# A dense up product as seven block products, on 768 tokens at a time

## The edit

The dense up product is done by Strassen's scheme (in its form with 15 sums). The 512 x 256 weights of two blocks of F, block f and block f + 4 of the expert's eight, are halved both ways into four blocks A; the 768 tokens of a third of the batch are a matrix x (512 x 768), halved into four blocks B of 256 x 384. Seven products of such blocks replace eight. The sums on the weight side are GpSimd's (`w1_sums`), those on the x side are too (once for 768 tokens, used by all 16 units of that third), and the seven sums behind the products are VectorE's, four of them written back into PSUM.

A unit is one such pair of blocks of F for 768 tokens: 3 thirds x 4 experts x 4 pairs = 48 units. Weights come in units of 1 MB, one load each, two units deep; ScalarE now makes the rounded parts. The down product of a unit is 6 blocks of 128 tokens, 6 matmuls of 512 columns each, in banks 4 to 6. All 48 units are written out, without hardware loops. x of the first third is turned while the last three top-1 tiles run (`turn_first`, 24 transposes); that of the later thirds is loaded again and turned during units (`turn_parts`, 12 rounds of 4). The output sums have ten slots of 128 rows, stored as each third ends.

```diff
 TOK = N // P
+SUPERS = 3
+BLOCKS = TOK // SUPERS
+HALF_T = BLOCKS * P // 2
+KC = DC // 2
+FB = F // P // 2
+PER_SUPER = E2 * FB
+UNITS = SUPERS * PER_SUPER
...
+            def load_unit(u):
+                if u < 2:
+                    sp.wait_ge(split_done, E1 * CHUNKS - 1 + u)
+                else:
+                    sp.wait_ge(w2_ready, u - 1)
+                sp.dma_start(raw[:, u % 2, :], weights[:, unit_at(u):unit_at(u) + UNIT]).then_inc(raw_in[u % 2], 16)
...
+            def w1_sums(u):
+                a21, a11, a12, a22 = w1_parts(u)
+                for k, (to, x, y, op) in enumerate(((a22, a21, a22, ALU.add), (a21, a11, a21, ALU.subtract),
+                                                    (a11, a22, a11, ALU.subtract), (a12, a12, a11, ALU.subtract))):
+                    pool.wait_ge(w_sums, SUMS * u + k + 1)
+                    g.tensor_tensor(to, x, y, op).then_inc(w_sums, 1)
...
+            t1, t2, t4 = x0_t12[:, 0], x0_t12[:, 1], x0_t4[:]
+            g.tensor_tensor(t1, b12, b11, ALU.subtract).then_inc(x0_sums, 1)
+            pool.wait_ge(x0_sums, 1)
+            g.tensor_tensor(t2, b22, t1, ALU.subtract).then_inc(x0_sums, 1)
+            g.tensor_tensor(b12, b22, b12, ALU.subtract).then_inc(x0_sums, 1)
+            pool.wait_ge(x0_sums, 2)
+            g.tensor_tensor(t4, b21, t2, ALU.subtract).then_inc(x0_sums, 1)
...
+            for u in range(-1, UNITS - 1):
+                if u >= 0:
+                    pool.wait_ge(w2_hi, u + 1)
+                    w2_low(u + 1)
+                if u + 2 < UNITS:
+                    pool.wait_ge(wa_hi, u + 2)
+                    w1_blocks_low(u + 2)
+                    w1_sums(u + 2)
+                    pool.wait_ge(ws_hi, u + 2)
+                    w1_sums_low(u + 2)
...
+            def w2_high(u):
+                act.wait_ge(raw_in[u % 2], raw_loads(u))
+                if u >= 2:
+                    act.wait_ge(y2_ready, BLOCKS * (u - 1))
+                a.copy(W2h[u % 2][:].rearrange("p f x -> p (f x)"), raw[:, u % 2, 4 * KC * P:UNIT]).then_inc(w2_hi, 1)
...
+            def copy_first(u):
+                act.wait_ge(prod, PRODUCTS * u + 1)
+                if u > 0:
+                    act.wait_ge(mixed, MIXES * (u - 1) + 5)
+                a.copy(p1_sb[:], ps[:, 0, 0:HALF_T]).then_inc(first_copied, 1)
+            def high(u):
+                if u >= 2:
+                    act.wait_ge(y2_ready, BLOCKS * (u - 1))
+                for k, (bank, f, half) in enumerate(((2, 1, 1), (0, 0, 0), (1, 0, 1), (3, 1, 0))):
+                    act.wait_ge(mixed, MIXES * u + 4 + k)
+                    a.activation(Hh[u % 2][:, f, half * HALF_T:(half + 1) * HALF_T], ps[:, bank, 0:HALF_T],
+                                 ACT.Relu).then_inc(h2_hi, 1)
...
+            for u in range(UNITS - 1):
+                w2_high(u + 1)
+                copy_first(u + 1)
+                if u + 2 < UNITS:
+                    w1_blocks_high(u + 2)
+                high(u + 1)
+                n = round_due(u)
+                if n is not None:
+                n = part_due(u, BLOCKS_SPLIT_AT)
+                if n is not None:
...
+            def products(u):
+                a_, b_, c_, d_ = (ps[:, i, 0:HALF_T] for i in range(4))
+                if u > 0:
+                    dve.wait_ge(mixed, MIXES * u)
+                dve.wait_ge(first_copied, u + 1)
+                dve.wait_ge(prod, PRODUCTS * u + 2)
+                v.tensor_tensor(u2_sb[:], b_, p1_sb[:], ALU.add).then_inc(mixed, 1)
+                dve.wait_ge(mixed, MIXES * u + 1)
+                dve.wait_ge(prod, PRODUCTS * u + 3)
+                v.tensor_tensor(u4_sb[:], c_, u2_sb[:], ALU.add).then_inc(mixed, 1)
+                dve.wait_ge(prod, PRODUCTS * u + 4)
+                v.tensor_tensor(u3_sb[:], d_, u2_sb[:], ALU.add).then_inc(mixed, 1)
+                dve.wait_ge(mixed, MIXES * u + 3)
+                v.tensor_tensor(c_, c_, u3_sb[:], ALU.add).then_inc(mixed, 1)
+                dve.wait_ge(prod, PRODUCTS * u + 5)
+                v.tensor_tensor(a_, a_, p1_sb[:], ALU.add).then_inc(mixed, 1)
+                h2_low(u, 0, 2, 1, 1)
+                dve.wait_ge(prod, PRODUCTS * u + 6)
+                v.tensor_tensor(b_, b_, u4_sb[:], ALU.add).then_inc(mixed, 1)
+                h2_low(u, 1, 0, 0, 0)
+                dve.wait_ge(prod, PRODUCTS * u + 7)
+                v.tensor_tensor(d_, d_, u3_sb[:], ALU.add).then_inc(mixed, 1)
+                h2_low(u, 2, 1, 0, 1)
+                h2_low(u, 3, 3, 1, 0)
+            def h2_low(u, k, bank, f, half):
+                cols = slice(half * HALF_T, (half + 1) * HALF_T)
+                dve.wait_ge(h2_hi, 4 * u + k + 1)
+                v.scalar_tensor_tensor(out=Hl[u % 2][:, f, cols], in0=ps[:, bank, 0:HALF_T], scalar=0.0,
+                                       in1=Hh[u % 2][:, f, cols].bitcast(F32), op0=ALU.max,
+                                       op1=ALU.subtract).then_inc(h2_lo, 1)
...
-            turn_y([0, 1])
+            up(total - 2)
+            turn_rows(total - 1)
+            turn_first(0)
+            turn_first(1)
+            down(total - 3)
+            turn_h(total - 2)
+            turn_first(2)
+            turn_first(3)
+            up(total - 1)
+            turn_first(4)
+            turn_first(5)
+            down(total - 2)
+            turn_h(total - 1)
             down(total - 1)
...
+            def product(u, bank, w, x):
+                i, b = u // PER_SUPER % 2, u % 2
+                k = 0
+                for c in range(KC):
+                    for wt, xt in ((Uh[b], Xh[i]), (Ul[b], Xh[i]), (Uh[b], Xl[i])):
+                        last = mm(ps[:, bank, 0:HALF_T], wt[:, w, c * P:(c + 1) * P], xt[:, c, x, :],
+                                  start=(k == 0), stop=(k == 3 * KC - 1))
+                        k += 1
+                return last
...
+            def up2(u):
+                pe.wait_ge(w1_ready, u + 1)
+                x_ready(u, 1)
+                if u > 0:
+                    pe.wait_ge(h2_lo, 4 * (u - 1) + 2)
+                product(u, 0, WA11, XB11).then_inc(prod, 1)
+                if u == 0:
+                    x_ready(u, 2)
+                else:
+                    pe.wait_ge(h2_lo, 4 * (u - 1) + 3)
+                product(u, 1, WS2, XT2).then_inc(prod, 1)
+                if u == 0:
+                    x_ready(u, 3)
+                product(u, 2, WS1, XT1).then_inc(prod, 1)
+                if u == 0:
+                    x_ready(u, 4)
+                else:
+                    pe.wait_ge(h2_lo, 4 * (u - 1) + 4)
+                product(u, 3, WS3, XT3).then_inc(prod, 1)
+                if u == 0:
+                    x_ready(u, 5)
+                pe.wait_ge(first_copied, u + 1)
+                product(u, 0, WA12, XB21).then_inc(prod, 1)
+                if u == 0:
+                    x_ready(u, 6)
+                pe.wait_ge(mixed, MIXES * u + 1)
+                product(u, 1, WS4, XB22).then_inc(prod, 1)
+                if u == 0:
+                    x_ready(u, 7)
+                pe.wait_ge(mixed, MIXES * u + 3)
+                product(u, 3, WA22, XT4).then_inc(prod, 1)
...
+            def down2(u):
+                b = u % 2
+                pe.wait_ge(w2_ready, u + 1)
+                pe.wait_ge(h2_lo, 4 * u + 4)
+                for t in range(BLOCKS):
+                    if u == 0 and t == 1:
+                        pe.wait_ge(y_copied, total + 1)
+                    if u > 0 or t >= 3:
+                        pe.wait_ge(acc_done, BLOCKS * u + t - 2)
+                    k, n = 0, 3 * 2
+                    for f in range(2):
+                        for ht, wt in ((Hh[b], W2h[b]), (Hh[b], W2l[b]), (Hl[b], W2h[b])):
+                            last = mm(ps[:, 4 + t % 3, :], ht[:, f, t * P:(t + 1) * P], wt[:, f, :],
                                       start=(k == 0), stop=(k == n - 1))
                             k += 1
                     last.then_inc(y2_ready, 1)
...
+            up2(0)
+            for u in range(UNITS):
+                if u + 1 < UNITS:
+                    up2(u + 1)
+                n = round_due(u)
+                if n is not None:
+                    turn_parts(n)
+                down2(u)
```

More of the change, by code:

```diff
@@ L272, in build @@
         acc_done = sem("acc_done")
-        stored = sem("stored")
+        stored = [sem(f"stored{i}") for i in range(RING)]
         PV_LAG = 4
@@ L586, in _, with w1_parts @@
-            pool.wait_ge(tokens_read, 1)
-            last = ((E2 * QUARTERS) - 1) * GROUPS
-            for k in range(TOK):
-                pool.wait_ge(acc_done, GT * last + GT + (k + 1))
-                g.indirect_dma_start(out, bass.IndirectOffsetOnAxis(ap=token[:, k:k + 1], axis=0),
-                                     acc[:, k, :], None).then_inc(stored, 16)
+            pool.sem_inc(slot0_free, 1)
+            def w1_parts(u):
+                r = raw[:, u % 2, 0:4 * KC * P].rearrange("p (o x) -> p o x", o=4)
```

(36 more changed lines are left out.)

452 lines of the change are left out of this document (268 added, 184 removed).

## The program it belongs to

```python
def _moe2_ref(x, domain_probs, w1, w2):
    p = domain_probs / (domain_probs.sum(-1, keepdims=True) + 1e-09)
    out = np.zeros((N, D), dtype=np.float32)
    for e in range(E):
        h = np.maximum(x @ w1[e], 0.0)          # the up product
        out += p[:, e:e + 1] * (h @ w2[e])      # the down product
    return out
```

## Where the time went without the edit

| | |
|---|---|
| median of 3 runs | 1295.71 us (1293.6 to 1297.31) |
| the profiled execution's own time | 1304.22 us |
| its span, first to last instruction | 1302.6 us |
| busy: TensorE matmul / weight load | 1268.8 / 1121.0 us |
| busy: VectorE / GpSimd / ScalarE | 568.4 / 364.5 / 260.2 us |
| mean granted TensorE clock | 0.989 of full speed |
| dense stage on TensorE | from 481.21 us to about 1293 us |

### One profiled run, no edit

How to read it: one execution, slowest core, us unless ns; L and a number is a source line. 1 busy time by engine, 2 the same in 40 slices (tenths; PEclk the granted TensorE clock), 3 DMA queues, 4 the chain that set the end, 5 groups by cost and what they waited for, 6 DMA issues and landing times.

```text
span 1302.6 us, 20845 instructions
## 1 busy us (share of the span) xinstructions
PE 1268.8 (97%) x6794; PEld 1121.0 (86%) x6795; DVE 568.4 (44%) x1283; ACT 260.2 (20%) x566; POOL 364.5 (28%) x188
## 2 busy tenths in 40 slices
PE   7999998999999989999999999999999999999997
PEld 6888876788888879999999999999999999999996
DVE  5777677222223235433433444433434443434343
ACT  5655551111111122111111111111111111111110
POOL 4565675565566540003003003003002001100013
PEclk8999999999999999999999999999999999999999
DMA  7566747788878772003003003002002101000012
GB/s 284 185 241 252 273 140 261 264 295 305 301 272 326 293 273 65 1 1 129 1 0 129 1 1 121 9 1 97 32 0 78 50 0 65 1 1 1 1 49 97
DMA packets 37375, 159.33 MB, mean 122 GB/s; under 512 B 7376, under 2 KB 7504, under 8 KB 22992
## 3 DMA queue, kind: packets, MB, share of 16 engines
q1 hardware_dynamic: 15984, 82.95, 17.6%
q0 software_dynamic: 9824, 59.85, 12.4%
q10 hardware_dynamic: 11520, 15.89, 3.8%
HBM read 141.00 MB, written 17.76 MB: 122 GB/s over the span
## 4 chain that ended last, share of the span: by engine, by line
PE 91%; DVE 4%; POOL 2%; DMA 1%; issue 1%; ACT 0%; POOLq 0%; ACTq 0%; DVEq 0%
PE ps L1342 31%; PE ps L1355 31%; PE ps L1283 9%; PE ps L1269 8%; PE ps L1192 4%; PE ps L1175 2%; PE ps L1163 1%; PE ps L1294 1%; PE ps L1164 1%; PE ps L1206 1%; PE ps L1224 1%; DMA x_rows<-x_by_expert 1%; DVE qk_split L781 1%; POOL k_lo L445 1%; POOL qk_split L453 1%
## 5 line engine op out<-in xcount | busy, mean ns | idle before, releaser
L1342 PE MATMUL ps<-x_t_hi,w_split 128*128 (+1 forms) x1536 | 392.9, 336 | 3.0 <-issue 2.8
L1355 PE MATMUL ps<-w_split,h_t_hi 128*128 128x512 f32 x1152 | 360.6, 394 | 0.0
L1342 PEld LDWEIGHTS ps<-x_t_hi,w_split 128*128 128x128 f32 x1536 | 280.5, 188 | 11.6 <-issue 3.0
L1110 DVE SCALAR_TENSOR_TENSOR out_sums<-ps,share_token,out_sums 128x512 f32 (+1 forms) x270 | 202.8, 751 | 169.9 <-PE ps L1355 169.9
L1342 PE MATMUL ps<-x_t_lo,w_split 128*128 (+1 forms) x768 | 258.7, 337 | 0.0
L1355 PEld LDWEIGHTS ps<-w_split,h_t_hi 128*128 128x128 f32 x1152 | 215.5, 189 | 42.2
L500 POOL TENSOR_TENSOR w_split<-w_raw,w_split 128x2048 fp32r<-128x2048 f32 x47 | 215.8, 4604 | 84.5 <-DMA w_split<-weights 69.3
L1096 DVE SCALAR_TENSOR_TENSOR h_t_lo<-ps,h_t_hi 128x384 fp32r<-128x384 f32 x192 | 107.0, 557 | 301.8 <-ACT h_t_hi L747 301.8
L747 ACT ACTIVATE h_t_hi<-ps 128x384 fp32r<-128x384 f32 x192 | 94.2, 490 | 700.7 <-PE ps L1342 700.7
L1355 PE MATMUL ps<-w_split,h_t_lo 128*128 128x512 f32 x576 | 227.5, 395 | 0.0
L494 POOL DMA_DIRECT2D w_split<-weights x20 | 11.0, 554 | 569.1 <-PE ps L1355 552.9
(11 more groups left out here) (160 smaller groups left out, 1000.7 us busy)
## 6 DMA issues: line engine op xcount, KB each, us to landing
w_split<-weights POOLq DMA_DIRECT2D x48, 1024.0 KB, 7.6
w_raw<-weights SPq DMA_DIRECT2D x48, 1024.0 KB, 4.8
qk_raw<-q_k_turned SPq DMA_DIRECT2D x16, 1152.0 KB, 5.9
v_one<-v_ones SPq DMA_DIRECT2D x16, 365.0 KB, 3.5
y_sorted<-y ACTq DMA_DIRECT2D x22, 256.0 KB, 3.8
x_rows<-x_by_expert ACTq DMA_DIRECT2D x20, 256.0 KB, 4.1
y_rows<-y_sorted ACTq DMA_DIRECT2D x18, 260.0 KB, 2.9
v_t<-v_turned SPq DMA_DIRECT2D x16, 288.0 KB, 6.2
```

The lines of the kernel that those rows point to most:

```text
L1110: v.scalar_tensor_tensor(out=a_, in0=ps[:, 2 + k, :], scalar=p_, in1=a_, op0=ALU.mult, op1=ALU.add).then_inc(acc_done, 1)
L1342: last = mm(ps[:, f, 0:GROUP], wt[:, q // 2, at:at + P], xt[:, c, x], start=(k == 0), stop=(k == 3 * DC - 1))
L1355: last = mm(ps[:, 2 + t, :], ht[:, par, f, t * P:(t + 1) * P], wt[:, 2 + q // 2, at:at + D], start=(k == 0), stop=(k == n - 1))
```

## Measured

Faster: a run takes 3.4% less time than it did.

The changed kernel takes 1251.75 us (median of 4 runs, 1248.97 to 1252.83) against 1295.46 for the kernel before on the same chip: a ratio of 0.9659, 95% interval [0.9638, 0.968]. That is 43.7 us less; the forecast was 50.7 less, 1245.0, with a range of 1238 to 1269. Its profiled execution took 1252.83 us, with a span of 1251.2.

A forecast was written before the change was run, and what follows sets the result against it. TensorE alone bounds the dense stage: start 481.8 + units 752.6 + transposes 4.9 + second-unit wait 2.1 + low clock 1.0 = 1242.4 for TensorE's end. That is -50.7 us, median 1295.7 to 1245.0, range 1238 to 1269.

The forecast's parts named there:

- The up product: Dense stage: 2016 matmuls of 384 columns instead of 2304, 288 removed at 0.1745 us, saving 50.3 us; unit 15.68 us.
- VectorE: Within a unit: 10.6 of 15.68 us busy, first addition done 1.05 us before the fourth down block needs it; cost 0.
- 2.1 us late per unit: Lateness of VectorE's chain, from PSUM sums of 1.08 us each, beyond which the rival said nothing is gained.
- GpSimd and ScalarE: Weight preparation within a unit: chain done at 12.5 us, needed at 15.68, cover 3.2 us; cost 0.
- The seam: Between top-1 and dense stages: 2.5 us of transposes plus 1.5 of row wait put the dense start at 481.8.
- the wait for the rows: At the second six-block turn before the dense stage: TensorE waits for the sixth row load, 1.5 us (1.0 to 2.9).
- the low clock: After the waits around the dense stage's start: TensorE at reduced clock loses 1.0 us, between 0 and 3.2.
- The second unit: Start of the dense stage: weights ready 9.4 us in, TensorE free at 7.3, wait 2.1 us (1.5 to 4).
- VectorE's chain: Rival in each dense unit: VectorE's sums run 0.5 us late, + 24 us, 1269; chance 0.09.
- The seam going badly: Rival at the dense stage's start: late rows, 4 us second-unit wait, half clock, 1250.5 us; within the forecast case, chance 0.76.
- GpSimd's chain: Rival in each unit: four dependent 256-column weight sums at 2.64 us or more, + 263, about 1508 us; chance 0.08.
- Instruction supply: Rival in the dense stage written without hardware loops: waits for instructions, 0.3 us per unit, + 14, 1259; chance 0.05.

The follow-up runs named there:

- the extra product: The changed kernel with each unit's seventh product issued twice, eight products again: 1299.72 us, ratio to the kernel before 1.0006.
- the two kernels with extra sums: The changed kernel with two or four needless 384-column VectorE sums per unit ahead of the last two low parts: 1250.96 us with two, 1286.26 with four.
- the second profile: The changed kernel run and profiled again, unchanged, on another chip: 1253.09 us, ratio 0.9646 to the kernel before.
- early rows: The changed kernel with ScalarE issuing the six sorted-row loads one top-1 tile earlier: 1243.94 us, 0.9592; repeated on another chip, 1246.69 us, 0.9599.
- early weights: The changed kernel with the second unit's up weights rounded and started inside the last top-1 tile: alone 1247.6 us, ratio 0.9621.
- the held GpSimd subtraction: On the changed kernel with rows and weights early, GpSimd's last second-unit subtraction waits for VectorE's last low part of x: 1240.1 us, ratio 0.955.

## Afterwards

### Why the prediction was right, and where its steps were off

**The up product: right.** Forecast -50.3 us for 288 matmuls; the extra product puts them at 49.9. In units, 15.58 us instead of 15.68: 4.8 less over 48, of which 3 since every other down product takes 8.20 instead of 8.37, and the rest in the up products, 7.31 and 7.28 instead of 7.33. The 48 transposes cost 5.3 instead of 4.9. By the Trainium skill ("TensorE: Matmul & The Clock Gate", Back-to-back issue gap) the saving would have been 46.8, an estimate from its N/2.4 + 2.5 ns; the trace does not agree, 0.173 us for a matmul of 384 columns, and it decides.

**VectorE: right.** The PSUM sums take 0.556 to 0.567 us, forecast 0.557. The cover is 11.4 - 9.7 = 1.7 instead of 1.05 us, and the two kernels with extra sums lie on either side of it. (The rival's "2.1 us late per unit" is how much later the chain would be; less the cover of 1.05 it makes a unit 1.05 late, which is what eats the gain.)

**GpSimd and ScalarE: right.** Sums of 256 columns 0.74 (forecast 0.66 + 0.08), chain done after 12.3 us (12.5), cover 3.2 (3.2).

**The seam: this step failed, as two terms that were too small.** The forecast from the turn to the first dense matmul was 481.8 - 451.74 = 30.1 us; it took 37.3 and 35.0. Its skeleton was good: with the rows there in time it is 28.7, and 30.1 - 1.5 = 28.6. What was mis-sized is, first, the wait for the rows: 1.5 forecast (1.0 to 2.9), 1.67 + 0.73 + 1.35 = 3.75 measured, and 1.37 + 0.75 + 0.85 = 2.97 in the second profile. I took one late load near the median of its line; two were late, all landed in 3.2 to 4.9 us, and TensorE stood a further 1.35 us behind them for which the profile names no releaser. From start to start the place costs 4.4 and 4.1 us. Second, the low clock: 1.0 us for all places (0 to 3.2). In the first profile it was 2.5 behind the rows (12 matmuls at 0.44 instead of 0.23), 1.6 behind the wait for h (5.59 us from there to the dense stage in the second profile, 7.20 in the first) and 1.7 behind the second unit's, 5.8 together. In the second profile it was 2.3 behind the rows and nothing at the two other places. The half clock after a wait had a row, the twelve matmuls at 481.21, and it should have been carried into the range at each new wait, not once in part. The wait for h was forecast as 2.80 from turn to down product, and is 477.39 - 474.59 = 2.80.

**The second unit: inside its bounds, too small.** Forecast 2.1 (1.5 to 4), measured 3.50. The chain from the stage's start is 11.0 us instead of 9.4. GpSimd's subtraction took 2.44 instead of 1.8 and its sums 3.79 instead of 3.0, beside a low part of x. The prediction counted that neighbourhood at VectorE, about 2 us once (it was 2.60 instead of 0.95), and left out that GpSimd is held as well.

**The sum.** Dense stage, first matmul to last sum: 760.8 forecast, 758.6 measured, by -4.8 (unit), +0.4 (transposes), +1.4 (second unit), +0.7 (its clock). Tail 8.0 instead of 9.3, for which I have no reason. The profiled execution came out at 1252.83 where 1253.5 was forecast, but only because its untouched first part was 4.5 us shorter and so hid most of the seam's 7.2. The second profile hides nothing in its first part (451.42 against 451.74): there the seam is 4.9 over, the dense stage 3.8 under and the tail 1.2 under, and 1253.09 agrees because these errors cancel. Both times part of the agreement is luck.

**The median.** It is 6.75 us above the forecast: in the first profile seam +7.2, dense stage -2.2, tail -1.3 make +3.7, in the second the three make -0.1. The remaining 3 or 7 go with the offset: the 8.5 us that I took off were those of one execution. The same comparison leaves something open. Without the first part, the profiled executions give 850.7 - 802.0 = 48.7 us between the two kernels (means of two), and the medians give 43.7 and 44.6. The difference is within what the first part scatters, and no run here says whether the change also costs there.

**The rivals.** VectorE's chain did not happen. The seam going badly happened, but its figure of 1250.5 is near the measured 1251.75 partly by luck: it had +1.4 for the rows, +1.9 for the second unit and +2.2 for the clock, where the first profile has +2.9, +1.4 and +4.8, and the faster units and the shorter tail take 6 back. GpSimd's chain did not happen. Instruction supply did not happen: 42 and 36 matmuls ran at the old pace without the loops.

**A version that beats both** is early rows, early weights and the held GpSimd subtraction: 1240.1 us, 0.955 [0.9525, 0.9575]. Against the early rows alone its lead is not clear (0.9599 [0.9574, 0.9623]).

### What to carry to other kernels

Where one engine fills a stage, price a change by its removed instructions times their measured spacing, then find for each helper engine the one operation that the next matmul waits for, and compare due time with done time: that gave the unit's time here to 1%. Spend the remaining care on the seams, where each load must be followed from its issue to its landing with the slow end of its row, and each new wait of TensorE may cost as much again in low clock, or nothing. Compare kernels stretch by stretch between common marks; the difference of one profiled execution from the median is not a constant, and the mean granted clock listed with each run tells much of it.

### What the runs showed of the hardware that was not expected

- The same down product of 36 matmuls takes 8.20 and 8.37 us in turn, unit by unit, and the units use two sets of buffers in turn; the time of a matmul of 512 columns is 0.228 or 0.232. Whether the buffers or something else does it is not known.
- The clock after a wait differs between executions of one kernel: after the same 3.50 us, 0.70 in one and 1.00 in the other. In the second profile of the kernel before, six matmuls ran at full speed after the 2.81 us, and the half clock came 1.1 us later.
- A sum with both output and one input in PSUM costs VectorE no more (0.556) than one that ends in SBUF (0.558).
- VectorE's operation with two SBUF inputs of 768 columns and GpSimd's are both longer side by side: 0.96 us becomes 1.45 beside short sums of 0.74, which become 1.39, and up to 3.14 beside a long one.
